# Moving the q, k and v splits of a fused attention and MLP kernel, and reordering its prologue

## The diff under test

ScalarE and GpSimd take q and k of a group three slots ahead of its scores (before: two), v on ScalarE one slot and on GpSimd two slots behind them (before: two ahead). In the prologue the first four blocks of `w_c` are four first halves, then come four second halves; rows 4 to 7 of `w_last` are loaded at step 1 and no longer at step 0; the loads of attention stand behind the first weight block of a step and ahead of the rest; GpSimd takes the low part of v ahead of k and q, and makes the crossing mask at step 2.

```diff
-WC_BLOCKS = [(0, 0), (1, 0), (0, 1), (1, 1)] + [(c, h) for c in range(2, CF) for h in range(2)]
+WC_BLOCKS = [(c, h) for h in range(2) for c in range(BANKS)] + [(c, h) for c in range(BANKS, CF) for h in range(2)]
...
-    w_out2 = {0: (4, 5, 6, 7)}.get(i, ())
-    ring = range(blocks_by(i - 1) if i else 2, blocks_by(i))
-    attn = [("v", i + 1), ("qk", i + 2)]
-    return [*(("m", k) for k in w_out2), *(("ring", p) for p in ring), *(x for x in attn if x[1] < GROUPS)]
+    w_out2 = {1: (4, 5, 6, 7)}.get(i, ())
+    ring = [("ring", p) for p in range(blocks_by(i - 1) if i else 2, blocks_by(i))]
+    attn = [x for x in (("v", i + 1), ("qk", i + 2)) if x[1] < GROUPS]
+    return [*ring[:1], *attn, *(("m", k) for k in w_out2), *ring[1:]]
...
             for i in range(-1, PRE_STEPS):
+                if 0 <= i < GROUPS:
+                    low_v(0, i)
                 for kind, x in pre_items(i):
                     if kind == "qk":
                         low_k(0, x)
                         low_q(0, x)
-                if 0 <= i < GROUPS:
-                    low_v(0, i)
-                if i == 0:
+                if i == 2:
                     crossing_mask()
...
             for n in range(B * SLOTS):
-                for b, g in groups_at(0, n + 2):
-                    low_k(b, g)
-                    low_q(b, g)
-                    low_v(b, g)
+                for group in groups_at(0, n + 3):
+                    low_k(*group)
+                    low_q(*group)
+                for group in groups_at(0, n - 2):
+                    low_v(*group)
...
                 for group in groups_at(0, n):
                     exp(*group)
-                for group in groups_at(0, n + 2):
+                for group in groups_at(0, n + 3):
                     high_qk(*group)
+                for group in groups_at(0, n - 1):
                     high_v(*group)
```

## The program it belongs to

```python
# q, k, v: (4, 8, 576, 64)
scores = q @ k.T / sqrt(64)
# heads 0-3: 0 <= i - j < 32;  heads 4-7: 0 <= i - j < 128 and (i - j) % 4 == 0
attn = softmax(where(mask, scores, -1e9))
x = (attn @ v)                       # as (2304, 512)
h = x @ w_in                         # (512, 2048)
x1 = maximum(0.01 * h, h) @ w_out    # (2048, 512)
a, b = x1 @ w1, x1 @ w2              # (512, 1024) each
out = ((a * b) @ w3) @ w_last        # (1024, 1024), (1024, 512)
```

## Baseline

| | |
|---|---|
| median of 3 runs | 849.51 us |
| profiled execution, its own time | 851.33 us |
| its span | 849.3 us |
| TensorE matmul (PE) busy | 830.6 us (98%) |
| TensorE weight load (PEld) busy | 680.0 us (80%) |
| VectorE (DVE) busy | 545.2 us (64%) |
| GpSimd (POOL) busy | 484.8 us (57%) |
| ScalarE (ACT) busy | 349.4 us (41%) |
| DMA | 99.36 MB, mean 117 GB/s |

### Profiler output for the unedited kernel

The page is one execution under the profiler, slowest core; times in us unless marked ns, Lnnn a source line. Parts: engine busy times, 40 slices in busy tenths (PEclk is TensorE's granted clock), DMA queues, the critical chain, the costliest instruction groups (busy, mean ns, idle before and its releaser), DMA issues.

```text
span 849.3 us, 12099 instructions
## 1 busy us (share of the span) xinstructions
PE 830.6 (98%) x4160; PEld 680.0 (80%) x4160; DVE 545.2 (64%) x964; ACT 349.4 (41%) x969; POOL 484.8 (57%) x384
## 2 busy tenths in 40 slices
PE   7899999999999999999999999999999999999998
PEld 2555787888888878888888788888888888888887
DVE  2689468778973687879825787899278831145620
ACT  2686345445642454455524534555234410022211
POOL 3655558776774677877646787777433343233320
PEclk9999999999999999999999999999999999999999
DMA  9673654444434445544344455543512222212001
GB/s 251 186 197 116 186 144 124 139 136 132 132 112 131 118 126 166 140 128 127 112 125 125 127 139 151 142 131 97 151 51 65 69 66 75 63 50 76 1 19 56
DMA packets 59004, 99.36 MB, mean 117 GB/s; under 512 B 8768, under 2 KB 19008, under 8 KB 58944
## 3 DMA queue, kind: packets, MB, share of 16 engines
q1 hardware_dynamic: 54528, 93.87, 39.2%
q10 hardware_dynamic: 4416, 4.72, 1.6%
HBM read 91.75 MB, written 6.82 MB: 116 GB/s over the span
## 4 chain that ended last, share of the span: by engine, by line
PE 85%; DVE 5%; ACT 3%; POOL 2%; issue 1%; DMA 1%; SPq 1%; ACTq 0%; POOLq 0%
PE unit_ps L884 66%; PE score_ps L907 5%; PE o_ps L833 3%; PE unit_ps L846 3%; PE o_ps L907 2%; PE turn_ps L907 2%; PE score_ps L812 2%; PE turn_ps L820 1%; DMA qk_raw<-attn_qk 1%; POOL qk_hi L408 1%; POOL qk_hi L415 1%; ACT probs L644 1%; DVE probs L481 1%; DVE stats L484 1%; DVE probs L478 1%
## 5 line engine op out<-in xcount | busy, mean ns | idle before, releaser
L397 POOL TENSOR_TENSOR w_lo<-w_raw,w_hi 128x512 fp32r<-128x512 f32 x224 | 325.8, 1464 | 263.9 <-DVE w_hi L464 256.1
L884 PE MATMUL unit_ps<-x_hi,w_hi 128*128 128x512 f32 x512 | 200.9, 392 | 0.0
L884 PE MATMUL unit_ps<-x_lo,w_hi 128*128 128x512 f32 x512 | 200.2, 391 | 0.0
L884 PE MATMUL unit_ps<-x_hi,w_lo 128*128 128x512 f32 x512 | 199.4, 389 | 0.0
L884 PE MATMUL unit_ps<-g_hi,w_hi 128*128 128x512 f32 x384 | 151.3, 394 | 0.0
L884 PE MATMUL unit_ps<-g_lo,w_hi 128*128 128x512 f32 x384 | 150.5, 392 | 0.0
L884 PE MATMUL unit_ps<-g_hi,w_lo 128*128 128x512 f32 x384 | 149.6, 390 | 0.0
L464 DVE CAST w_hi<-w_raw 128x512 fp32r<-128x512 f32 x218 | 116.3, 547 | 36.8 <-PE unit_ps L884 14.0
L884 PEld LDWEIGHTS unit_ps<-x_hi,w_lo 128*128 128x128 f32 x512 | 96.2, 188 | 20.8
L884 PEld LDWEIGHTS unit_ps<-x_hi,w_hi 128*128 128x128 f32 x512 | 96.3, 188 | 18.4 <-issue 0.2
L884 PEld LDWEIGHTS unit_ps<-x_lo,w_hi 128*128 128x128 f32 x512 | 96.3, 188 | 17.8 <-issue 0.2
(11 more groups left out here) (105 smaller groups left out, 1240.4 us busy)
## 6 DMA issues: line engine op xcount, KB each, us to landing
w_raw<-w SPq DMA_DIRECT2D x80, 256.0 KB, 2.9
qk_raw<-attn_qk SPq DMA_DIRECT2D x96, 208.0 KB, 4.0
w_raw<-w_in SPq DMA_DIRECT2D x64, 256.0 KB, 2.7
w_raw<-w_out SPq DMA_DIRECT2D x64, 256.0 KB, 2.7
w_raw<-w_c SPq DMA_DIRECT2D x32, 256.0 KB, 2.7
v_raw<-attn_v SPq DMA_DIRECT2D x48, 128.0 KB, 3.8
out_t<-tmp ACTq DMA_DIRECT2D x16, 256.0 KB, 3.1
m_raw<-w_last SPq DMA_DIRECT2D x8, 256.0 KB, 7.5
```

What stands on the lines that cost most here:

```text
L397: pool.tensor_tensor(w_lo[:, slot, :], w_raw[:, raw_slot, :], w_hi[:, slot, :].bitcast(F32), ALU.subtract).then_inc(w_lo_made, 1)
L884: last = pe.matmul(unit_ps[u % BANKS][:], w[:, s % RING, cols], m[:, k0 + k, 0:MAIN], start=first and k == 0 and n == 0, stop=final and k ...
```

## Measured

About level: a run takes 0.3% less time than it did.

The changed kernel takes 847.18 us (median of 17 runs, 846.32 to 847.87) against 849.51 us (17 runs, 846.68 to 851.95): the ratio is 0.997, 95% interval 0.9959 to 0.998. It is faster, by 2.3 us; 8.7 us had been forecast. The profiled executions are 851.33 us before and 846.32 us after, at the slow end of one spread and the fast end of the other, so their distance of 5.0 us is more than that of the medians.

What follows compares the result with a forecast made beforehand. TensorE was taken to bound the kernel, busy 830.6 of 849.3 us, so only its waits could be won: 849.5 - 4.1 (prologue) - 4.6 (slots) = 840.8 us, range 838.0 to 845.5 us.

Steps and rivals of the forecast that it cites:

- The prologue, forecast at 4.1 us: Prologue: TensorE stands 2.6 us for v's low part, then 1.5 us more in slow products; all 4.1 us should go.
- Nothing gives the prologue's gain back: After the prologue: VectorE, which the chain follows from about 58 us, starts its own sequence earlier by as much, 4.1 us.
- ScalarE's wait for an older value product before it converts v, 22.9 us: Three batches with folded attention: v waits 22.9 us over 21 times; putting v behind the scores frees that order.
- The slots, forecast at 4.6 us gained: Three batches with folded attention: splitting q and k a slot earlier cuts TensorE's 5.3 us wait for q's low part; 4.6 us counted.
- The strongest way to the other side: Late second halves cost TensorE 6 us, conversions behind exponentials delay evacuations; about 852 us; slower by over 0.2% had chance 0.05.

## Looking back

### Why the prediction was wrong

The main cause of the measured outcome: the new prologue gains 3.6 us (alone, it took 846.10 us against 849.72 us on the same chip), and the moved splits in the slots, which were to gain 4.6 us, give back 1.1 us of that by the times (the changed kernel takes 847.18 us) and 1.4 us by the traces (173.97 for 173.48 us in each of three batches).

- **The prologue, forecast at 4.1 us: right in its mechanism, but not in its size.** The step was that the first value product waits 2.6 us behind a late load and that 1.5 us more go in slow instructions after it. Measured with the prologue alone: 3.6 us. The wait for v's low part is gone, and the granted clock at 28 to 32 us is 1.00, where it was 0.73. I had read the 4.1 us from one execution, 851.33 us, at the slow end of the 17 runs before (846.68 to 851.95). In another execution with the old prologue, 850.46 us, the same wait was 1.96 us and the granted clock stayed at 1.00, so the 1.5 us were not there to be won. With the old load order put back into the changed kernel, it took 848.23 us and up to 851.8 us in single runs, which points to the load's landing as a source of that spread.
- **Nothing gives the prologue's gain back: right.** The products started at 91.7 us before and at 85.3 us after in the profiled executions, and with the prologue alone they then took 757.8 us to the end, against 757.6 us before. The 6.4 us between these two executions are more than the 4.1 us, as the first of them is a long one; 1.9 us of them were won by the second head group's scores, ahead of the wait that the forecast counted, and which part of the change won these isn't known.
- **ScalarE's wait for an older value product before it converts v, 22.9 us: it went as forecast, and nothing shows that it was worth anything by itself.** In the slots none of TensorE's waits was for v.
- **The slots, forecast at 4.6 us gained: this is the step that failed.** It said that splitting q and k a slot earlier, with v behind the scores, frees the order, and that only a remainder stays where the exponentials delay ScalarE. The wait for q's low part did fall, from 5.3 to 1.4 us, but a wait of 1.58 us came up before the first turn of each batch. "A slot earlier" put the conversion right behind the exponentials, the busiest place of ScalarE's list. With it there, the scaling of an ended product starts 0.79 us later against the scores, and VectorE's normalisation, two instructions on, ends 2.55 us later, where 0.87 us were to spare: the turn starts 1.7 us later, which uses up what the missing wait of 1.45 us for q's low part gives.
- **The other 1.76 us** of those 2.55 are VectorE held up by GpSimd, whose list had stood 4.53 us for that same conversion and then ran without a gap. The Trainium skill, "SBUF — State Buffer", section "Who interferes with whom", says that VectorE and GpSimd share a pair of ports, and that where an instruction of VectorE needs the pair, whichever of the two issues first has it for its whole instruction. The trace agrees: a small addition begun 0.14 us into a GpSimd operation of 1.10 us took 0.99 us for its usual 0.16. Cutting GpSimd's own work on q and k to 8 columns left 1.39 of the 1.58 us, since its weight parts moved up into the gap; that kernel took 844.76 us, most of its gain lying at two later places of a batch.
- **What shows it:** with that one conversion moved ahead of the exponentials, into 2.27 us in which ScalarE was waiting anyway, the kernel took 841.85 us, 5.3 us less, and the wait fell from 1.58 to 0.20 us. VectorE's start was back by the 0.79 us and the addition at 0.15 us; the normalisation stayed at 1.60 us. A batch then takes 172.03 us, 1.45 us less than before the change; three of those are 4.4 us, near the 4.6 us that I had forecast for the slots. With all conversions of a batch moved so, the kernel took 856.10 us: in the last groups of a batch VectorE was then busy for 41.87 of 42.66 us, and behind a wait of 1.89 us TensorE ran at a granted clock of 0.63 for 4 us.
- **The strongest way to the other side** had two parts. One was that the second halves of the last product's weights land late, which didn't come: TensorE waited 6.2 us for those weights before and 5.4 us after, at the start of the kernel. The other was that conversions behind the exponentials delay the product evacuations (the scaling of ended products) "by as much as it saves", which did. I had the mechanism, and gave it to a rival without counting it: the rows to do so (idle time of ScalarE before the exponentials, the distance from scores to turn) were in the trace.

Three things stay open. What lengthens VectorE's instructions with all conversions ahead was read from its busy time and not isolated. How much the new order of blocks by itself gives in the prologue wasn't tried; it was in every run that had the other two parts. And the old load order costs 1.05 us by the times and 2.6 us by the ratios to the kernel before, measured beside each.

### What to carry to other kernels

When work is moved earlier in an in-order list, look at what it now stands in front of, and follow that to the engine that waits last; the distance between when a result comes and when it is wanted (0.87 us here) is the allowance. A wait of an engine for another can be a good place to put work into: the same conversion cost 5.3 us behind the exponentials as compared with ahead of them. But it has to be tried place by place: with every conversion moved so, the kernel was 8.9 us slower. And take a saving that begins at a load from several executions, as the one profiled may be at either end of the spread.

### What the runs showed of the hardware

- Three of VectorE's instructions on data in SBUF, the on-chip memory, took up to six times as long while GpSimd was in one that had begun earlier: 0.99 for 0.16 us (addition, 96x4), 1.62 for 0.69 us (normalisation, 96x512), 1.11 for 0.42 us (conversion, 128x512). The masking of scores, read from PSUM, where TensorE puts its results, took 0.68 to 0.69 us in both kernels.
- After 2.58 us without work in the prologue, TensorE's granted clock was 0.84 and then 0.73 over the next two stretches of 4 us, and four quarter products took 2.89 us where they took 1.72 us at full clock. A wait of 1.89 us in the slots, in the kernel with all conversions ahead, was followed by 0.63 in a stretch of 4 us; a wait of 1.96 us in the prologue, in the run with only the slots' splits moved, was followed by 1.00.
